# Filler products on TensorE ahead of the first attention tiles of an attention and expert kernel

### Which function is being tuned?

```python
# attention: B, H, S, D = 4, 8, 768, 48
f = 1.0 / (1.0 + np.exp(-f_logit))
for t in range(S):
    state = f[:, :, t, :, None] * state + np.einsum('bhd,bhe->bhde', k[:, :, t], v[:, :, t])
    y[:, :, t] = np.einsum('bhd,bhde->bhe', q[:, :, t], state)
x = y.transpose(0, 2, 1, 3).reshape(B * S, H * D)          # 3072 rows of 384
# one of 8 experts for each row (normed row times normed embedding / tau, softmax, argmax)
out[mask] = gate_w[mask, None] * (np.maximum(x[mask] @ w1[e], 0.0) @ w2[e])   # F = 1024
# last stage, F = 1536
out = (x @ w_a) * (x @ w_b) @ w_out
```

### What does the change do?

A constant of ones is set as GpSimd's first and is waited for by itself. `keep_warm` moves to the front, takes the bank that it writes, and multiplies ones by ones in place of identity by ones. TensorE runs seven of its products ahead of its wait for `ident`, eight behind exponents 0 and eight behind exponents 1, all into bank 7, which nothing uses until the embeddings' transposes overwrite it. The counts of the constants' semaphore are moved by one to suit the new order.

```diff
-    FOR_PE, FOR_DVE, SETUP = 5, 7, 16
+    FOR_WARMTH, FOR_PE, FOR_DVE, SETUP = 1, 6, 8, 16
...
     @block.gpsimd
     def _(pool):
 
+        pool.memset(ones[:, :], 1.0).then_inc(const_ready, 1)
         for i in range(2):
             pool.memset(sp[i][:, :, :, D:], 0.0).then_inc(const_ready, 1)
         pool.memset(ident[:, :], 0.0).then_inc(const_ready, 1)
         pool.memset(tri[:, :], 1.0).then_inc(const_ready, 1)
-        pool.wait_ge(const_ready, 4)
+        pool.wait_ge(const_ready, 5)
...
-        pool.memset(ones[:, :], 1.0).then_inc(const_ready, 1)
...
     @block.tensor
     def _(pe):
+        def keep_warm(n, to=5):
+            for _ in range(n):
+                pe.matmul(bank[to][:, 0:P], ones[:, :], ones[:, :], start=True, stop=True)
+
+        pe.wait_ge(const_ready, FOR_WARMTH)
+        keep_warm(7, 7)
         pe.wait_ge(const_ready, FOR_PE)
...
                 if not (first and b < 1):
                     exponents(m - 1, (b - 1) % B, early=first and b < 2)
+                    if first and b < 3:
+                        keep_warm(8 if b < 2 else 8, 7)
                 if not (first and b < 2):
                     keys(m - 2, (b - 2) % B, early=first and b < 3)
...
-        def keep_warm(n):
-            for _ in range(n):
-                pe.matmul(bank[5][:, 0:P], ident[:, :], ones[:, :], start=True, stop=True)
```

### What did one profiled run look like?

The page is one execution under the profiler, slowest core; times in us unless marked ns, Lnnn a source line. Parts: engine busy times, 40 slices in busy tenths (PEclk is TensorE's granted clock), DMA queues, the critical chain, the costliest instruction groups (busy, mean ns, idle before and its releaser), DMA issues.

```text
span 800.6 us, 14741 instructions
## 1 busy us (share of the span) xinstructions
PE 781.9 (98%) x5244; PEld 709.3 (89%) x5245; DVE 527.2 (66%) x922; ACT 379.3 (47%) x720; POOL 143.4 (18%) x209
## 2 busy tenths in 40 slices
PE   5999999899999999999999999999999999999998
PEld 4899987699999999998888888888888888888898
DVE  6788887757454543647878888666766765676542
ACT  4777774546444454535444445332443443344232
POOL 5544441413324123100000001000200100010021
PEclk9999999799999999999999999999999999999999
DMA  9777761664533442531111111101210210120011
GB/s 217 183 206 199 199 210 53 158 200 168 187 119 117 157 143 93 198 116 31 53 39 41 41 40 61 57 21 40 79 33 27 66 55 20 40 80 20 0 40 40
DMA packets 60094, 77.02 MB, mean 96 GB/s; under 512 B 12785, under 2 KB 49678, under 8 KB 58894
## 3 DMA queue, kind: packets, MB, share of 16 engines
q1 hardware_dynamic: 55694, 65.37, 27.3%
q0 software_dynamic: 4352, 11.04, 4.4%
HBM read 66.92 MB, written 9.48 MB: 95 GB/s over the span
## 4 chain that ended last, share of the span: by engine, by line
PE 95%; ACT 2%; issue 1%; DVE 1%; DMA 1%; POOL 0%; ACTq 0%; DVEq 0%
PE sums L1184 9%; PE high_banks L1184 9%; PE sums L1125 9%; PE low_banks L1114 7%; PE scores L1114 7%; PE scores L1178 6%; PE scores L1177 6%; PE scores L1174 6%; PE low_banks L1174 5%; PE low_banks L1178 5%; PE low_banks L1177 5%; PE high_banks L1125 4%; PE scores L952 4%; PE sums L968 3%; PE high_banks L941 3%; PE sums L959 2%
## 5 line engine op out<-in xcount | busy, mean ns | idle before, releaser
L658 POOL DMA_INDIRECT out<-out_sb,placed x24 | 25.0, 1042 | 444.2 <-ACT out_sb L872 438.3
L861 ACT ACTIVATE part<-scores 128x512 f32<-128x512 f32 x72 | 43.0, 598 | 129.1 <-DVE part L1661 86.0
L1548 DVE TENSOR_TENSOR wab_lo<-wab_raw,wab_hi 128x640 fp32r<-128x640 f32 x72 | 59.0, 820 | 11.9 <-ACT wab_hi L793 11.9
L867 ACT ACTIVATE h_hi<-held 128x512 fp32r<-128x512 f32 x72 | 43.3, 626 | 48.1 <-DVE held L1657 36.3
L1670 DVE TENSOR_TENSOR h_lo<-held,h_hi 128x512 fp32r<-128x512 f32 x72 | 49.1, 685 | 18.6 <-ACT h_hi L867 18.6
L1532 DVE SCALAR_TENSOR_TENSOR h_lo<-low_banks,h_hi 128x432 fp32r<-128x432 f32 x32 | 19.3, 605 | 54.8 <-ACT h_hi L780 54.6
L793 ACT ACTIVATE wab_hi<-wab_raw 128x640 fp32r<-128x640 f32 x72 | 52.6, 732 | 1.9 <-DVE wab_raw L1543 1.9
L1174 PE MATMUL low_banks<-direct_hi,wab_hi 128*128 128x512 f32 x132 | 51.4, 390 | 0.4 <-DVE mixed_lo L1573 0.4
L1178 PE MATMUL low_banks<-direct_hi,wab_lo 128*128 128x512 f32 x132 | 51.7, 391 | 0.0
L1177 PE MATMUL low_banks<-yT_lo,wab_hi 128*128 128x512 f32 x132 | 51.6, 391 | 0.0
L861 ACT ACTIVATE part<-low_banks 128x512 f32<-128x512 f32 x36 | 21.5, 597 | 60.0 <-DVE part L1661 38.3
(11 more groups left out here) (264 smaller groups left out, 2187.7 us busy)
## 6 DMA issues: line engine op xcount, KB each, us to landing
wab_raw<-in_wab SPq DMA_DIRECT2D x36, 384.0 KB, 3.6
w_raw<-in_w SPq DMA_DIRECT2D x8, 1536.0 KB, 6.5
w_raw<-in_w SPq DMA_DIRECT2D x32, 384.0 KB, 4.5
tok<-in_tok SPq DMA_DIRECT2D x48, 192.0 KB, 3.2
qk_all<-in_chan SPq DMA_DIRECT2D x48, 192.0 KB, 3.3
xd<-xst SPq DMA_DIRECT2D x24, 192.0 KB, 1.9
wout_raw<-in_wout SPq DMA_DIRECT2D x1, 1536.0 KB, 6.5
wout_raw<-in_wout SPq DMA_DIRECT2D x1, 768.0 KB, 4.4
```

Source lines behind the costliest of these rows:

```text
L861: act.activation(to[:, :], of[:, :], ACT.Copy).then_inc(kept, 1)
L867: act.activation(h2_hi[h2_at(s)][:, :], held[home[order[s]]][:, :], ACT.Copy).then_inc(h2h, 1)
L1548: dve.tensor_tensor(wab_lo[n % 2][:, blocks, :], wab_raw[n % 2][:, 6 * part:6 * part + 5, :], wab_hi[n % 2][:, blocks, :].bitcast(fp32), A ...
```

### How long did it take before?

| | before |
|---|---|
| median of 3 executions | 802.78 us (802.0 to 802.84) |
| profiled execution: its time, its span | 801.86 us, 800.6 us |
| TensorE (PE) busy | 781.9 us, 98% of the span, 5244 products |
| VectorE (DVE) busy | 527.2 us, 66% |
| ScalarE (ACT) busy | 379.3 us, 47% |
| GpSimd (POOL) busy | 143.4 us, 18% |
| chain of waits that ended last | PE 95%, ACT 2%, issue 1%, DVE 1%, DMA 1% |
| PE busy within 0 to 10 us, 10 to 20 us | 2.43 us, 9.05 us |
| PE busy within 20 to 32 us, 32 to 100 us | 11.82 us, 68.00 us |

### What happened to the run time?

The kernel needs nearly the same time, 0.46% more.

The changed kernel takes 805.96 us (803.55 to 807.51, 13 runs) against 802.23 us (801.73 to 802.84, 13 runs) of the kernel before: ratio 1.0046, 95% interval 1.0037 to 1.0055. It is slower by 3.7 us. The profiled execution took 805.61 us, with a span of 804.3 us.

The account below looks back on a forecast made before the run. A chain of alternating TensorE and VectorE work bounds the first 22 us, with TensorE slow. Faster keys and scores repay the 1.45 us delay, and shorter VectorE waits win about 2.2 us: 800.5 us, between 799.2 and 802.2 us.

Parts of the forecast that it names:

- 2.2 us won in the attention: VectorE's second and third waits, 1.35 and 1.02 us, nearly all go behind fast products: 2.37 us, less a little.
- TensorE is without a gap and nearly the whole chain is its own, so what is won arrives at the end: Behind 32 us, TensorE was taken to bound nearly the whole chain, so the attention's gain of about 2.2 us would reach the end.
- fillers that do not raise the clock: In the attention, 1.45 us of delay stay and later products gain nothing: 804.2 us; slower was given 0.06.
- TensorE is fast sooner with the fillers: At the start, TensorE busy without a gap from 4.65 us should be fast from about 11 us, perhaps already at 8.
- the last eight fillers: Run from 9.0 to 11.2 us, they delay the keys' transposes from 9.75 to 11.2 us, by 1.45 us.
- The fillers' length: Each of 23 products was put at 0.27 us while slow; the first seven from about 1.1 to 3.0 us.
- the wait that was to stay: VectorE's first wait for scores, 1.10 us, stays; part goes if TensorE is fast already at 8 us, 3.3 us in all.
- one that was to go: VectorE's third wait for TensorE, 1.02 us, stands behind products then fast, so nearly all of it goes.

### Why was the prediction wrong?

The prediction said 800.5 us, faster, by 2.2 us won in the attention and carried to the end: the fillers, products whose result nobody reads, were to raise TensorE's clock sooner. The kernel came out 3.7 us slower, 805.96 us against 802.23 us.

**Main cause.** The 23 filler products are 92 more instructions in TensorE's program, and all code behind them stands that much later. At the new place TensorE waited 3.57 us ahead of the second expert, for nothing that the profile shows; the reading is that, in the loop over the experts, it jumps over a group of products that this pass does not use, and the jump's target had not been brought in. Its clock fell in the wait: the granted clock was 1.00 in the stretch before and 0.62 from 182 to 186 us, and 18 products took 4.75 us in place of 3.12. Windows of the changed kernel (stretch, length, busy time and count of TensorE's matmuls, weight loads, VectorE, ScalarE and GpSimd, granted clock, transfers):

```profile
174.00:178.00 4.00, 4.00 (x25) 4.00 (x24) 4.00 (x7) 4.00 (x9) 0.69 (x1) 1.00 0.97 376
178.00:182.00 4.00, 0.52 (x3) 0.20 (x2) 1.43 (x2) 1.06 (x3) 0.00 (x0) 0.95 0.04 12
182.00:186.00 4.00, 3.91 (x15) 3.92 (x16) 0.15 (x1) 0.72 (x2) 0.00 (x0) 0.62 0.00 0
```

That the place of the code costs this is shown and not only argued. The kernel before, with the same number of instructions written into a branch that is never taken and nothing else changed, took 808.53 us against 802.38 us and had such a wait, of 3.94 us. The changed kernel, with 164 more instructions in that branch, 256 in all, took 800.88 us, all fillers executed. 200 instructions in that branch of the kernel before cost nothing, 802.54 us. That the missing thing is the jump's target is argued, from the packets of the instruction queue (in the changed kernel one as the wait begins, one before it ends, none in the 16 us ahead) and from the count of instructions; no run took the jump itself away. The size of a packet fits: 26 packets in 0.43 MB are some 256 instructions each, and 256 more instructions gave the old place back.

**The step that failed** is "TensorE is without a gap and nearly the whole chain is its own, so what is won arrives at the end". The gain did arrive as far as the first expert, 1.48 us of it. What was left out is that a change to an engine's program ahead of a loop also moves the loop: behind the first expert stood 3.57 us of waiting and 1.63 us of slow products, 5.2 us that the forecast put at nothing. "Without a gap" was also read too far: it rested on the stretch from 32 to 100 us, while the kernel before has a gap of 2.47 us up to 148.37 us, in which TensorE waits for the rows of the first expert. From the token table, just ahead of that, to the first expert's first product the lead went from 1.81 to 1.48 us. The one way to a slower kernel that the prediction priced, fillers that do not raise the clock, was not what happened.

**What was right.** That TensorE is fast sooner with the fillers: the first four transposes took 0.63 us in place of 1.09. That came sooner than forecast, ahead of 4.63 us and not at 8 to 11 us, so the last eight fillers, which were to put off the transposes of the scaled keys by 1.45 us, delayed nothing: these started at 9.27 us, 9.75 before. It was not so in each profile: in that of the changed kernel with 164 more instructions, the transposes of 4.61 us still took 1.09 us and those of 7.96 us 0.60, and the keys' started at 10.19 us.

**What was mis-sized.** The fillers' length, 0.27 us each at the slow rate, that of a transpose: a filler is two matmuls, and the first seven took 3.27 us, 0.47 us each. They reached nearly to the first transposes and not to 3.0 us. Mis-sized too was the gain of 2.2 us. It was to come from VectorE's second and third wait for TensorE, 1.35 and 1.02 us, with the first, 1.10 us, staying. In the changed kernel the first went; the second shrank to 0.52 us, the third grew to 1.36 us. The clock did not stay up: behind a wait of 1.73 us for the scaled keys the granted clock was 0.50 from 16 to 20 us, and the products that VectorE's third wait is for took 1.95 us, as before. At the token table the gain was 1.81 us. With the 164 more instructions, the profiled execution, in which the clock held, took 798.76 us, 3.6 us less than the 802.38 us of before; of the nine others one took as little, the rest 800.35 to 802.43 us. That their median, 800.88 us, lies near the forecast of 800.5 us is in part luck: in the changed kernel the wait that was to stay went, and one that was to go grew.

### What carries over to other kernels?

Instructions added to an engine whose program branches further on were not free here even where the engine idles, 92 of them cost 6.15 us by their place alone: hold the trace of the loops behind them against the old one, and look for waits that nothing in the profile ended and for instruction packets inside them. A simple control is the same number of instructions in a branch that is never taken; if it reproduces the loss, move the code by a little more or less before judging the change itself. What fillers win is less where the clock does not hold: 3.6 us here in the profiled execution in which it held, with a mean granted clock of 0.994, and 1.5 us at the median of ten, eight of them with 0.989 to 0.991.

### What did the runs show of the hardware that was not expected?

- The waits of 3.57 and 3.94 us cost more than themselves on TensorE: the products behind them ran at the slow rate (granted clock 0.62 and 0.60 from 182 to 186 us), for 1.63 us more in one run and 2.74 us more in the other.
- The loop has eight passes, and the wait without a releaser came once, behind the first. The loop, both groups counted, is 693 instructions long in the listing. In the changed kernel the instruction queue then brought nothing until 373 us, in the last pass, so the passes up to there ran on what had been brought in before.
- The granted clock column reads 1.00 for the first 20 us of the kernel before, where four transposes take 1.09 to 1.11 us against 0.60 later; in the changed kernel it reads 0.50 from 16 to 20 us for products of the same slow rate, the sums of 1.95 us in both. At the start of these traces the durations have to be read, not the column.
